# The last MLP group holds the last 384 tokens as they stand; the decays are normalised in pieces 1, 2, 1

## The chip, the cores and the metric

One core of a Trainium2 chip runs the whole kernel. The metric is the device time of one execution in microseconds (us), the median over runs.

## What is computed

Three stages follow one another. The first is a gated linear recurrence with a complex decay, for 2 x 8 heads of 768 steps and 48 channels:

```python
mag = np.sqrt(a_re * a_re + a_im * a_im)
scale = np.minimum(mag, 0.999) / (mag + 1e-06)
a_re_n, a_im_n = a_re * scale, a_im * scale
for t in range(S):                 # S_re, S_im: 48 x 48 per head
    S_re, S_im = a_re_n*S_re - a_im_n*S_im + outer(k[t], v[t]), a_re_n*S_im + a_im_n*S_re
    y[t] = q[t] @ S_re
```

Its output, 1,536 tokens of 384 values, goes to a mixture of 8 experts: each token goes to the expert with the largest logit, at most 384 tokens (the capacity) per expert, `y = relu(x @ w1[e]) @ w2[e]`, times the gate's probability. The third stage is an RMS-normalised gated MLP over all tokens with 1,536 hidden values: `out = (silu(xn @ w_gate) * (xn @ w_val)) @ w_out`. Every matrix product of the experts and the MLP is done as three products of the high and low halves of its operands.

## The kernel before

The kernel has no planner: each engine has its program written out by hand, in the order in which it runs, and waits on semaphores. SP (SyncE) issues the plain loads and most stores, POOL (GpSimd) the indirect transfers, ACT the stores of the expert outputs.

**Decays.** The decays lie as 128 partitions (head and chunk) of 96 steps and 48 channels, and are handled in four pieces of 24 steps (128x1152 values each). SP loads them first, the real and the imaginary half of each piece in turn (L316). For each piece DVE squares both halves (L840) and adds them (L844, `norm2`); ACT takes the root (L552), the logarithm (L556) and the exponential of its negative (L560), which gives an estimate of 1/mag; DVE refines that (L831, L832), forms the scale (L852) and multiplies both halves by it (L853; these four are `scale_a`). The squares of the fourth piece are made by ACT (L548). ACT goes through root, logarithm and exponential for pieces 0 and 1 together, then for 2 and 3. DVE's order is `norm2` of 0, 1, 2, `scale_a(0)`, `norm2(3)`, `scale_a` of 1, 2, 3. Then DVE multiplies the decays up over the steps (`multiply`, L873 to L879) and scales q (L896) and k (L907); TensorE turns them, and the chunks follow.

**Routing and ranks.** DVE computes each token's expert and its place there in 16 tiles of 96 tokens. After the first expert it writes for each token `entry` (the row of the expert output, the token's number, its gate), after the second its rank (L1244 to L1257): tokens that found no place come first, then the kept ones by expert. POOL writes the entries into `order_scratch` by rank with 16 indirect transfers (L499), and SP reads them back (L400). So the MLP takes the tokens in the order of their experts.

**Experts.** A loop over 8 experts loads w1 (into S1, L333) and w2 (S2, L338) one expert ahead, splits them on ACT and DVE, and runs the products on TensorE (L1509, L1553). ACT stores the outputs (L766) to `y_scratch`.

**MLP.** Four groups of 384 tokens, three tiles of 128 each. `fetch_y` (L468) gathers a group's rows from `y_scratch` by `order`. The first group reads rows of the first five experts alone, so that it can be fetched while the last ones run; POOL waits for all of w1 to be split, and for five experts' stores:

```python
            pool.wait_ge(s["w1_ready"], FT * E)
            pool.wait_ge(y_stored[0], 16 * MB * 4)
            pool.wait_ge(y_stored[1], 16 * MB * 3)
            fetch_y(0, 5 * CAP)
```

At the end of a group TensorE makes the output of each tile (L1595), DVE copies it out of PSUM into one of two buffers (L1275, `out_evac`), and POOL stores it to the tokens' rows of `out` with an indirect transfer (L521). SP waits for the last of these stores (L407); then all engines meet at the end of the program (L103).

Of the kernel before, what the change touches and what calls it, by code (L numbers as in the profile page):

```python
# [5 lines left out]
def gated_scan_moe_glu_kernel(  # L6
# [35 lines left out]
    ALU = mybir.AluOpType  # L42
# [37 lines left out]
    XN_BANK = (0, 1, 6)  # L80
    NYG = 2 * TO
    PC = F2 // (E // 2)
    TINY = 2.0 ** -100
# [19 lines left out]
    with ctx:  # L103
        def sb(name, shape, dt=fp32):
            return ctx.enter_context(nc.sbuf_tensor(name, shape, dt))

        def sem(name):
            return ctx.enter_context(nc.semaphore(name))
# [99 lines left out]
        tiny_bias, lift_bias = sb("tiny_bias", [P, 1]), sb("lift_bias", [P, 1])  # L208
        sign = sb("sign", [R, 1])
        before = sb("before", [P, P], bf16)  # L210
        ones = sb("ones", [P, P], bf16)
# [77 lines left out]
        yg_landed = [sem(f"yg_landed{i}") for i in range(NYG)]  # L289
        out_stored = [sem(f"out_stored{i}") for i in range(2)]  # L290

        def nth(i, n, per, k):
# [8 lines left out]
        LATE = NG // NPC // 2  # L301
        DVE_SQUARES = 3

# [6 lines left out]
        def _(sp):  # L310
# [93 lines left out]
            sp.dma_start(SO, moe2_w_out.rearrange("(t p) m -> p t m", p=P)).then_inc(s["wo_loaded"], 16)  # L404

            for n in range(2):
                sp.wait_ge(out_stored[n], 16 * NT // 2)  # L407

        @block.gpsimd
        def _(pool):  # L410
# [85 lines left out]
            pool.wait_ge(s["entry_ready"], 2)  # L496
            pool.wait_ge(s["rank_ready"], 1)
            for t in range(NX):
# [10 lines left out]
            pool.wait_ge(s["w1_ready"], FT * E)  # L509
            pool.wait_ge(y_stored[0], 16 * MB * 4)  # L510
            pool.wait_ge(y_stored[1], 16 * MB * 3)
            fetch_y(0, 5 * CAP)
            for n in range(2):
                pool.wait_ge(y_stored[n], MB * (16 + 16 * E // 2))
            fetch_y(1)
            for g in range(2, NTB):
                pool.wait_ge(s["xn_turned"], KM * (g - 1))
                fetch_y(g)
            for t in range(NT):
                pool.wait_ge(s["o_evac"], t + 1)  # L520
                pool.indirect_dma_start(  # L521
                    out=out, out_offset=bass.IndirectOffsetOnAxis(ap=order[:, t, 1:2], axis=0),
                    in_=OS[:, t % 2, :], in_offset=None,
                    bounds_check=NTOK - 1, oob_is_err=False).then_inc(out_stored[t % 2], 16)
# [4 lines left out]
        def _(act):  # L529
# [4 lines left out]
            def raw(half, p):  # L534
                return RAW[:, half, p * PS:(p + 1) * PS, :]
# [4 lines left out]
            def steps(u):  # L540
                return u.rearrange("p (i d) -> p i d", d=D)

            def squares(p):
                act.wait_ge(a_loaded[p], 32)
                for half in range(2):
                    act.activation(steps(MAG[:, p, half]), raw(half, p), ACT.Square).then_inc(s["squares_ready"], 1)  # L548

            def magnitude(p):  # L550
# [11 lines left out]
            act.wait_ge(s["consts_ready"], 3)  # L562
            for pair in range(0, NPC, 2):
                for step in (squares, magnitude, log, inverse):
                    for p in (pair, pair + 1):
                        if step is not squares or p >= DVE_SQUARES:
                            step(p)

# [241 lines left out]
        def _(dve):  # L810
# [15 lines left out]
            def steps(u):  # L826
                return u.rearrange("p (i d) -> p i d", d=D)
# [8 lines left out]
            def norm2(p):  # L836
                if p < DVE_SQUARES:
                    dve.wait_ge(a_loaded[p], 32)
                    for half in range(2):
                        link(dve.tensor_tensor(steps(MAG[:, p, half]), part(RAW[:, half], p),  # L840
                                               part(RAW[:, half], p), ALU.mult))
                else:
                    dve.wait_ge(s["squares_ready"], 2 * (p - DVE_SQUARES) + 2)
                dve.scalar_tensor_tensor(out=MAG[:, p, 0], in0=MAG[:, p, 0], scalar=TINY,  # L844
                                         in1=MAG[:, p, 1], op0=ALU.add, op1=ALU.add)\
                   .then_inc(s["norm2_ready"], 1)
# [8 lines left out]

            for p in range(DVE_SQUARES):
                norm2(p)
            scale_a(0)
            for p in range(DVE_SQUARES, NPC):
                norm2(p)  # L860
            scale_a(1)
# [161 lines left out]
            with dve.If(ok < 1):  # L1023
# [5 lines left out]
                with dve.Fori(0, NC) as c:  # L1029
# [19 lines left out]
                    with dve.Fori(0, C) as i:  # L1049
# [6 lines left out]
                        def step(ins):  # L1056
                            ins.then_inc(s["general_step"], 1)
# [184 lines left out]

            totals = run[:, :, NX - 1:NX].rearrange("p e t -> p (e t)")
            link(dve.tensor_scalar(split[:, 1], totals, float(CAP), None, ALU.min))  # L1244
# [11 lines left out]
            link(dve.tensor_tensor(lost_at, lost_at, pos, ALU.add))  # L1256
            dve.tensor_tensor(rank_i[:], lost_at, kept_at, ALU.add).then_inc(s["rank_ready"], 1)  # L1257

# [12 lines left out]
            def out_evac(n):  # L1271
                dve.wait_ge(s["o_done"], n + 1)
                if n >= 2:
                    dve.wait_ge(out_stored[n % 2], 16 * (n // 2))
                dve.tensor_copy(OS[:, n % 2, :], bank[6 + n % 2][:, 0:DM]).then_inc(s["o_evac"], 1)  # L1275

# [348 lines left out]
```

## Time and profile before

| | |
|---|---|
| runs | 652.18, 652.40, 652.99 us; median 652.4 |
| the profiled execution's own time | 652.98 us |
| its span in the trace | 651.2 us, so 1.8 us lie around it |
| TensorE matmul busy (PE) | 525.5 us, 81% |
| VectorE busy (DVE) | 403.3 us, 62% |
| ScalarE busy (ACT) | 261.5 us, 40% |
| GpSimd busy (POOL) | 64.4 us, 10% |
| granted TensorE clock, mean | 0.95 of 2.4 GHz |

The profile is one execution. Times in its rows are microseconds from the start of the span, and names with a q (SPq, POOLq) are an engine's sequencer, which issues DMAs and waits. L521 is a line of the kernel. In a timeline row the first number is the start, the second the duration; in brackets stands how long the engine had been idle before it and what ended that.

### The profile page before, as it was taken

How to read it: one execution, taken by the hardware profiler on the slowest of the kernel's cores; microseconds unless marked ns; L12 is line 12 of the kernel's file. 1: busy time of each engine (PE TensorE's matmuls, PEld its weight loads, DVE VectorE, ACT ScalarE, POOL GpSimd, SP SyncE). 2: the span in 40 equal slices, each digit the busy share in tenths (PEclk: the TensorE clock that was granted, in tenths of full speed). 3: DMA queues.
4: the chain of work that ended last, by engine and by line, in shares of the span. 5: the costliest groups of instructions: out<-in, count | busy, mean ns of one | idle time of the engine just before them, and what ended most of it. 6: DMA issues, size and time to landing. Idle time of an engine off the chain costs nothing.

```text
span 651.2 us, 9679 instructions
## 1 busy us (share of the span) xinstructions
PE 525.5 (81%) x3765; PEld 518.5 (80%) x3765; DVE 403.3 (62%) x695; ACT 261.5 (40%) x507; POOL 64.4 (10%) x85
## 2 busy tenths in 40 slices
PE   0049404139999995499999999999999999999995
PEld 0039404138999994499999999999999999999995
DVE  5799999997775775488968887565024313512320
ACT  2842126279211113166657667455025203502310
POOL 2000000000000000311671002111100010010001
PEclk9999997659999997599999999999999999999998
DMA  8990000114822301657799863511000010000000
GB/s 327 319 178 1 1 1 1 72 72 168 262 58 75 91 28 31 209 166 241 249 231 312 264 237 143 194 50 37 25 12 1 1 37 0 2 25 12 1 13 25
DMA packets 55500, 67.92 MB, mean 104 GB/s; under 512 B 27424, under 2 KB 44832, under 8 KB 54944
## 3 DMA queue, kind: packets, MB, share of 16 engines
q1 hardware_dynamic: 49280, 56.28, 28.6%
q0 software_dynamic: 3072, 7.89, 3.7%
q10 hardware_dynamic: 3104, 3.16, 1.4%
q8 instruction: 28, 0.46, 0.3%
q14 instruction: 16, 0.13, 0.1%
HBM read 53.14 MB, written 14.17 MB: 103 GB/s over the span
## 4 chain that ended last, share of the span: by engine, by line
PE 69%; DVE 5%; DMA 3%; ACT 1%; issue 1%; SPq 0%; POOLq 0%; DVEq 0%; ACTq 0%; POOL 0%
PE bank L1509 31%; PE bank L1595 12%; PE bank L1553 8%; PE bank L1381 3%; PE bank L1442 3%; PE bank L1415 3%; PE bank L1444 3%; PE bank L1314 3%; DMA S<-in_moe_w_dram 2%; PE bank L1427 1%; DMA arena<-x_scratch,src_i 1%; DVE arena L907 1%; PE bank L1518 1%; PE bank L1528 1%; ACT W L700 1%
## 5 line engine op out<-in xcount | busy, mean ns | idle before, releaser
L1290 DVE TENSOR_TENSOR HF<-arena,bank 128x384 f32<-128x384 f32 x48 | 26.6, 553 | 91.2 <-PE bank L1509 86.7
L1509 PE MATMUL bank<-XNT,WG 128*128 128x384 f32 x432 | 82.9, 335 | 0.0
L1509 PE MATMUL bank<-XNT,WV 128*128 128x384 f32 x432 | 82.6, 334 | 0.0
L791 ACT ACTIVATE arena<-bank 128x384 f32<-128x384 f32 x48 | 23.6, 492 | 134.6 <-PE bank L1509 134.6
L1314 PE MATMUL bank<-ident,arena 128*96 128x128 f32 x192 | 28.5, 323 | 58.5 <-DVE arena L896 58.5
L1509 PEld LDWEIGHTS bank<-XNT,WV 128*128 128x128 f32 x432 | 75.6, 188 | 0.0
L1595 PE MATMUL bank<-WO,HT 128*128 128x384 f32 x432 | 75.5, 334 | 0.0
L1509 PEld LDWEIGHTS bank<-XNT,WG 128*128 128x128 f32 x432 | 75.5, 188 | 0.0
L1595 PEld LDWEIGHTS bank<-WO,HT 128*128 128x128 f32 x432 | 74.9, 188 | 0.0
L1509 PE MATMUL bank<-XDT,W 128*128 128x256 f32 x576 | 73.0, 288 | 2.0 <-DVE XDT L1168 1.3
L1314 PEld LDWEIGHTS bank<-ident,arena 128*96 128x96 f32 x192 | 26.7, 153 | 60.0 <-DVE arena L896 32.8
L1509 PEld LDWEIGHTS bank<-XDT,W 128*128 128x128 f32 x576 | 72.2, 197 | 2.8 <-issue 2.8
L1553 PE MATMUL bank<-W,HT 128*128 128x384 f32 x384 | 68.8, 336 | 0.0
L1553 PEld LDWEIGHTS bank<-W,HT 128*128 128x128 f32 x384 | 66.3, 188 | 0.0
L1336 PE MATMUL bank<-ident,arena 96*104 96x96 f32 x64 | 13.5, 370 | 42.2 <-DMA arena<-in_moe_w_gate_dram 42.2
L1275 DVE COPY arena<-bank 128x384 f32<-128x384 f32 x12 | 6.7, 557 | 63.4 <-PE bank L1595 63.4
L1336 PEld LDWEIGHTS bank<-ident,arena 96*104 96x104 f32 x64 | 11.1, 226 | 42.2 <-issue 42.2
L749 ACT ACTIVATE W<-S 128x384 fp32r<-128x384 f32 x64 | 33.3, 521 | 26.8 <-DVE arena L1224 26.8
L1205 DVE TENSOR_TENSOR W<-S,W 128x384 fp32r<-128x384 f32 x64 | 35.3, 552 | 8.3 <-ACT W L749 8.2
L1442 PE MATMUL bank<-arena 96*96 96x56 f32 x256 | 39.9, 247 | 0.0
L1444 PE MATMUL bank<-arena 96*96 96x56 f32 x224 | 37.3, 248 | 0.0
L1161 DVE TENSOR_TENSOR W<-S,W 128x384 fp32r<-128x384 f32 x64 | 30.7, 550 | 3.4 <-ACT W L700 2.5
(182 smaller groups left out, 846.8 us busy)
## 6 DMA issues: line engine op xcount, KB each, us to landing
S<-in_moe_w_dram SPq DMA_DIRECT2D x32, 768.0 KB, 6.6
kh_scratch<-arena SPq DMA_DIRECT2D x4, 1152.0 KB, 4.2
arena<-kh_scratch SPq DMA_DIRECT2D x6, 576.0 KB, 4.9
y_scratch<-arena ACTq DMA_DIRECT2D x16, 192.0 KB, 5.6
arena<-in_a_re_dram SPq DMA_DIRECT2D x4, 576.0 KB, 7.4
arena<-in_a_im_dram SPq DMA_DIRECT2D x4, 576.0 KB, 8.6
arena<-in_q_dram SPq DMA_DIRECT2D x4, 576.0 KB, 13.5
arena<-in_k_dram SPq DMA_DIRECT2D x4, 576.0 KB, 17.1
```

Source lines behind the costliest of these rows:

```text
L749: act.activation(W2[:, 0, f, :], S2[:, f, :], ACT.Copy).then_inc(s["w2_high"], 1)
L791: act.activation(SG[:, f % 2, :], bank[2 + f % 2][:, 0:TB], ACT.Silu)\
L1161: dve.tensor_tensor(W1[:, 1, :, fs], S1[:, :, fs], W1[:, 0, :, fs].bitcast(fp32), ALU.subtract).then_inc(s["w1_ready"], 1)
L1205: dve.tensor_tensor(W2[:, 1, f, :], S2[:, f, :], W2[:, 0, f, :].bitcast(fp32), ALU.subtract).then_inc(s["w2_ready"], 1)
L1290: dve.tensor_tensor(HF[:, f % 2, :], SG[:, f % 2, :], bank[4 + f % 2][:, 0:TB], ALU.mult)\
L1314: last = pe.transpose(bank[slot % 6][0:R, j * P:(j + 1) * P], src_b[:, g * TG + j].rearrange("p r d -> p (r d)"), ident[:])
L1336: last = pe.transpose(bank[g % 2][0:D + DW, j * C:(j + 1) * C], flat_v[:, at:at + D + DW], ident[0:C, 0:C])
L1442: last = pe.matmul(y, PR[:, c % 2, n, :], VVc[:, n, c, :], start=True, stop=(c == 0))
L1444: last = pe.matmul(y, QTc[:, n, c, :], ST[:, c % 2, n, :], start=False, stop=True)
L1509: last = pe.matmul(to, l, r, start=(n == 0), stop=(n == len(steps) - 1))
L1553: done = pe.matmul(bank[4 + j][:, 0:DM], HT[:, a, f, j * P:(j + 1) * P], W2[:, b, f, :], start=(f == 0 and k == 0), stop=(f == FT - 1 and ...
L1595: last = pe.matmul(bank[6 + n % 2][:, 0:DM], HT2[:, a, f, t * P:(t + 1) * P], WO[:, b, f, :], start=(f == 0 and k == 0), stop=(f == FT2 - ...
```

## The change

Three edits that hang together, and one by itself.

The last 384 tokens (4 of the 16 tiles of 96, one MLP group) are no longer ranked: their rank is their own number, and the other 1,152 are ranked among themselves. So the last group's rows of `out` are plain, and SP stores its three tiles with direct transfers; POOL keeps the indirect stores of the nine others. As fewer tokens are ranked, the first group can hold tokens of the first six experts, and its fetch waits for six experts' stores and reads six experts' rows.

By itself stands the order in which the decays are normalised: ACT makes the squares of piece 1 instead of piece 3, loads the table of the root with a small activation ahead of the data, and takes root, logarithm and exponential for piece 0, then for pieces 1 and 2, then for piece 3.

```diff
--- before.py
+++ after.py
@@ -79,6 +79,10 @@
     XN_AT = 10
     XN_BANK = (0, 1, 6)
     NYG = 2 * TO
+    TR = NT - TO
+    NR = NX - TB // C
+    EARLY = 6
+    assert NTOK - TB - (E - EARLY) * CAP >= TB
     PC = F2 // (E // 2)
     TINY = 2.0 ** -100
     SAFE = 1e-28
@@ -207,6 +211,7 @@
         swap_r = sb("swap_r", [R, R], f32r)
         tiny_bias, lift_bias = sb("tiny_bias", [P, 1]), sb("lift_bias", [P, 1])
         sign = sb("sign", [R, 1])
+        early = sb("early", [P, 1])
         before = sb("before", [P, P], bf16)
         ones = sb("ones", [P, P], bf16)
         slot_no = sb("slot_no", [P, MW], bf16)
@@ -288,6 +293,7 @@
         y_stored = [sem(f"y_stored{i}") for i in range(2)]
         yg_landed = [sem(f"yg_landed{i}") for i in range(NYG)]
         out_stored = [sem(f"out_stored{i}") for i in range(2)]
+        out_last = [sem(f"out_last{i}") for i in range(2)]
 
         def nth(i, n, per, k):
 
@@ -299,7 +305,6 @@
 
         SC_BANK = (1, 2, 7)
         LATE = NG // NPC // 2
-        DVE_SQUARES = 3
 
 
         PIECE_DONE = [2 * (JB - 1) + 2 * ((p + 1) * NB // NPC - 1) for p in range(NPC)]
@@ -403,8 +408,12 @@
             sp.wait_ge(s["w2_ready"], FT * E)
             sp.dma_start(SO, moe2_w_out.rearrange("(t p) m -> p t m", p=P)).then_inc(s["wo_loaded"], 16)
 
+            for t in range(TR, NT):
+                sp.wait_ge(s["o_evac"], t + 1)
+                sp.dma_start(out[t * P:(t + 1) * P, :], OS[:, t % 2, :]).then_inc(out_last[t % 2], 16)
             for n in range(2):
-                sp.wait_ge(out_stored[n], 16 * NT // 2)
+                sp.wait_ge(out_stored[n], 16 * len(range(n, TR, 2)))
+                sp.wait_ge(out_last[n], 16 * len(range(TR + (TR + n) % 2, NT, 2)))
 
         @block.gpsimd
         def _(pool):
@@ -494,7 +503,7 @@
             for e in range(2, 5):
                 fetch_x(e)
             pool.wait_ge(s["entry_ready"], 2)
-            pool.wait_ge(s["rank_ready"], 1)
+            pool.wait_ge(s["rank_ready"], 2)
             for t in range(NX):
                 pool.indirect_dma_start(
                     out=order_dram, out_offset=bass.IndirectOffsetOnAxis(ap=rank_i[:, t:t + 1], axis=0),
@@ -507,16 +516,16 @@
             pool.wait_ge(s["order_loaded"], 16)
             pool.wait_ge(s["y_cleared"], 16)
             pool.wait_ge(s["w1_ready"], FT * E)
-            pool.wait_ge(y_stored[0], 16 * MB * 4)
-            pool.wait_ge(y_stored[1], 16 * MB * 3)
-            fetch_y(0, 5 * CAP)
+            for n in range(2):
+                pool.wait_ge(y_stored[n], 16 * MB * (1 + EARLY // 2))
+            fetch_y(0, EARLY * CAP)
             for n in range(2):
                 pool.wait_ge(y_stored[n], MB * (16 + 16 * E // 2))
             fetch_y(1)
             for g in range(2, NTB):
                 pool.wait_ge(s["xn_turned"], KM * (g - 1))
                 fetch_y(g)
-            for t in range(NT):
+            for t in range(TR):
                 pool.wait_ge(s["o_evac"], t + 1)
                 pool.indirect_dma_start(
                     out=out, out_offset=bass.IndirectOffsetOnAxis(ap=order[:, t, 1:2], axis=0),
@@ -542,11 +551,6 @@
 
 
 
-            def squares(p):
-                act.wait_ge(a_loaded[p], 32)
-                for half in range(2):
-                    act.activation(steps(MAG[:, p, half]), raw(half, p), ACT.Square).then_inc(s["squares_ready"], 1)
-
             def magnitude(p):
                 act.wait_ge(s["norm2_ready"], p + 1)
                 act.activation(MAG[:, p, 1], MAG[:, p, 0], ACT.Sqrt).then_inc(s["mag_ready"], 1)
@@ -560,11 +564,14 @@
                 act.activation(MAG[:, p, 0], MAG[:, p, 0], ACT.Exp, scale=-1.0).then_inc(s["mag_inverse"], 1)
 
             act.wait_ge(s["consts_ready"], 3)
-            for pair in range(0, NPC, 2):
-                for step in (squares, magnitude, log, inverse):
-                    for p in (pair, pair + 1):
-                        if step is not squares or p >= DVE_SQUARES:
-                            step(p)
+            act.activation(early[:], tiny_bias[:, 0:1], ACT.Sqrt)
+            act.wait_ge(a_loaded[1], 32)
+            for half in range(2):
+                act.activation(steps(MAG[:, 1, half]), raw(half, 1), ACT.Square).then_inc(s["squares_ready"], 1)
+            for pieces in ((0,), (1, 2), (3,)):
+                for step in (magnitude, log, inverse):
+                    for p in pieces:
+                        step(p)
 
 
             for g in range(NV // TG):
@@ -834,13 +841,13 @@
 
 
             def norm2(p):
-                if p < DVE_SQUARES:
-                    dve.wait_ge(a_loaded[p], 32)
+                dve.wait_ge(a_loaded[p], 32)
+                if p == 1:
+                    dve.wait_ge(s["squares_ready"], 2)
+                else:
                     for half in range(2):
                         link(dve.tensor_tensor(steps(MAG[:, p, half]), part(RAW[:, half], p),
                                                part(RAW[:, half], p), ALU.mult))
-                else:
-                    dve.wait_ge(s["squares_ready"], 2 * (p - DVE_SQUARES) + 2)
                 dve.scalar_tensor_tensor(out=MAG[:, p, 0], in0=MAG[:, p, 0], scalar=TINY,
                                          in1=MAG[:, p, 1], op0=ALU.add, op1=ALU.add)\
                    .then_inc(s["norm2_ready"], 1)
@@ -853,11 +860,10 @@
                 dve.tensor_tensor(part(A, p), RAW[:, :, p * PS:(p + 1) * PS, :].rearrange("p r i d -> p i r d"),
                                   both(steps(u)), ALU.mult).then_inc(s["a_scaled"], 1)
 
-            for p in range(DVE_SQUARES):
+            for p in range(NPC - 1):
                 norm2(p)
             scale_a(0)
-            for p in range(DVE_SQUARES, NPC):
-                norm2(p)
+            norm2(NPC - 1)
             scale_a(1)
             scale_a(2)
             scale_a(3)
@@ -1240,7 +1246,7 @@
             expert(0, 1)
 
 
-            totals = run[:, :, NX - 1:NX].rearrange("p e t -> p (e t)")
+            totals = run[:, :, NR - 1:NR].rearrange("p e t -> p (e t)")
             link(dve.tensor_scalar(split[:, 1], totals, float(CAP), None, ALU.min))
             link(dve.tensor_tensor(split[:, 0], totals, split[:, 1], ALU.subtract))
             flat = "p w e -> p (w e)"
@@ -1254,7 +1260,9 @@
             link(dve.tensor_tensor(kept_at, kept_at, lost_at, ALU.subtract))
             link(dve.tensor_tensor(kept_at, kept_at, keep, ALU.mult))
             link(dve.tensor_tensor(lost_at, lost_at, pos, ALU.add))
-            dve.tensor_tensor(rank_i[:], lost_at, kept_at, ALU.add).then_inc(s["rank_ready"], 1)
+            dve.tensor_copy(rank_i[:, NR:NX], entry[:, NR:NX, 1]).then_inc(s["rank_ready"], 1)
+            dve.tensor_tensor(rank_i[:, 0:NR], lost_at[:, 0:NR], kept_at[:, 0:NR], ALU.add)\
+               .then_inc(s["rank_ready"], 1)
 
             with dve.Fori(1, E // 2 - 1) as i:
                 expert(i, 0)
@@ -1270,8 +1278,10 @@
 
             def out_evac(n):
                 dve.wait_ge(s["o_done"], n + 1)
-                if n >= 2:
+                if 2 <= n < TR + 2:
                     dve.wait_ge(out_stored[n % 2], 16 * (n // 2))
+                if n >= TR + 2:
+                    dve.wait_ge(out_last[n % 2], 16 * len(range(TR + (TR + n) % 2, n, 2)))
                 dve.tensor_copy(OS[:, n % 2, :], bank[6 + n % 2][:, 0:DM]).then_inc(s["o_evac"], 1)
 
             def wo_low(n):
```

## Rows read from the trace of the kernel before

**Rows 1.** Busy time by stretch: PE, PEld, DVE, ACT, POOL, then clock, DMA share, GB/s.
```profile
51.00:140.00 89.00, 30.64 (x187) 29.71 (x185) 86.17 (x92) 32.68 (x43) 0.00 (x0) 0.82 0.07 27
...
416.00:644.00 228.00, 227.97 (x1323) 227.00 (x1321) 71.64 (x148) 67.31 (x137) 19.85 (x20) 1.00 0.06 20
```

**Rows 2.** Timeline of the decays, DVE and ACT.
```profile
6.51 2.75 DVE L840 TENSOR_TENSOR arena<-arena 128x1152 f32<-128x1152 f32 x2 [6.51 <-DMA arena<-in_a_im_dram]
...
10.58 2.74 DVE L840 TENSOR_TENSOR arena<-arena 128x1152 f32<-128x1152 f32 x2
10.74 1.28 ACT L552 ACT_TABLE_LOAD   x1 [10.74 <-DVE arena L844]
...
12.03 1.16 ACT L552 ACTIVATE arena<-arena 128x1152 f32<-128x1152 f32 x1
...
17.22 2.40 ACT L556 ACTIVATE arena<-arena,tiny_bias 128x1152 f32<-128x1152 f32 x2
...
20.93 2.22 ACT L560 ACTIVATE arena<-arena 128x1152 f32<-128x1152 f32 x2
22.13 1.36 DVE L831 SCALAR_TENSOR_TENSOR arena<-arena 128x1152 f32<-128x1152 f32 x1 [3.36 <-ACT arena L560]
23.05 2.20 ACT L548 ACTIVATE arena<-arena 128x1152 f32<-128x1152 f32 x2
...
28.78 1.35 DVE L844 SCALAR_TENSOR_TENSOR arena<-arena 128x1152 f32<-128x1152 f32 x1
30.05 1.35 DVE L831 SCALAR_TENSOR_TENSOR arena<-arena 128x1152 f32<-128x1152 f32 x1
...
37.55 1.36 DVE L831 SCALAR_TENSOR_TENSOR arena<-arena 128x1152 f32<-128x1152 f32 x1 [0.77 <-ACT arena L560]
...
50.96 1.36 DVE L873 TENSOR_TENSOR arena<-arena 128x1152 f32<-128x1152 f32 x1
```

**Rows 3.** Timeline of ACT at the last expert: a root's table, a square, a root.
```profile
398.96 1.28 ACT L745 ACT_TABLE_LOAD   x1 [4.39 <-DVE arena L1224]
...
403.76 0.63 ACT L729 ACTIVATE arena<-arena,order 128x384 f32<-128x384 f32 x1
...
408.49 0.20 ACT L734 ACTIVATE arena<-arena 128x3 f32<-128x3 f32 x1 [0.76 <-DVE arena L1182]
```

**Rows 4.** DMA issues, us to landing: imaginary halves of pieces 1 (2.19), 2 (3.45).
```profile
arena<-in_a_im_dram SPq DMA_DIRECT2D x1, 576.0 KB, 7.8
...
arena<-in_a_im_dram SPq DMA_DIRECT2D x1, 576.0 KB, 9.5
```

**Rows 5.** Timeline: the rank's last instruction.
```profile
312.13 0.17 DVE L1257 TENSOR_TENSOR rank_i<-arena 96x16 int32<-96x16 f32 x1
```

**Rows 6.** Chain that ended last, a weight load; DMA issues, all loads of that kind.
```profile
328.13 13.21 DMA S<-in_moe_w_dram
...
S<-in_moe_w_dram SPq DMA_DIRECT2D x32, 768.0 KB, 6.6
```

**Rows 7.** DMA issues: the sixth expert's last store (issued 381.11); timeline: first gather.
```profile
y_scratch<-arena ACTq DMA_DIRECT2D x1, 192.0 KB, 5.7
...
395.57 1.27 POOL L468 DMA_INDIRECT arena<-y_scratch,order  x1 [38.12 <-DVE W L1161]
```

**Rows 8.** Timeline of the end.
```profile
644.01 0.56 DVE L1275 COPY arena<-bank 128x384 f32<-128x384 f32 x1 [5.69 <-PE bank L1595]
645.36 0.98 POOL L521 DMA_INDIRECT out_dram<-arena,order  x1 [5.26 <-DVE arena L1275]
```

**Rows 9.** Line L103, end of program: ns min/median/max, first and last start.
```profile
L103 POOLq DRAIN  x1: 5861/5861/5861, 645.1 to 645.1; - x1
...
L103 SPq DRAIN  x1: 7/7/7, 648.2 to 648.2; - x1
```

**Rows 10.** Stores' landing: line L521 (POOL, out), then line L766 (ACT, y_scratch).
```profile
DMA to landing us min/median/max: 2.6/2.6/2.6
...
DMA to landing us min/median/max: 1.9/5.6/8.5
```

## The prediction

> **What bounds the kernel now.** I read the busy time by stretch first, because the average over the span hides that the bound changes. From 51 to 140 us DVE is busy 86.17 of 89 us and TensorE 30.64; from 416 to 644 us TensorE is busy 227.97 of 228 us [rows 1]. So a microsecond that DVE saves before 51 us moves everything behind it, and a microsecond in the middle of the MLP can't be had by this change. That leaves three places: the decays ahead of 51 us, a few instructions in the ranks, and what stands behind the last matmul.
>
> The timeline of the decays comes next. DVE starts when the first piece has landed, at 6.51, and begins the prefix at 50.96 [rows 2]. Between the two it stands still twice for ACT's exponential: 3.36 us before 22.13 and 0.77 us before 37.55, 4.13 us in all [rows 2]. That is all that a new order can win, for the change leaves DVE the same work: six squares, four additions, four `scale_a`.
>
> Last I read the end. The copy of the last tile ends at 644.57 (644.01 + 0.56) [rows 8]. POOL's store starts at 645.36 and lands 2.6 us later, about 647.96 [rows 8, 10]; SP goes through its own drain at 648.2 [rows 9]. Yet the span ends at 651.2. What fills the gap is the POOL drain: it begins at 645.1 and takes 5.86 us, to 651.0 [rows 9]. So the store's landing isn't what the end waits for; the queue that issued it is.
>
> **The change part by part: the decays.** I walk the new order with durations from the same rows. DVE does `norm2(0)` as before, 4.07 us from 6.51 to 10.58 [rows 2]. Piece 1 now waits for ACT's squares. Its imaginary half lands at 2.19 + 7.8 = 9.99 [rows 4]; two squares take ACT 2.20 [rows 2], so to about 12.2. DVE's addition alone takes 1.27 (28.78 to 30.05) [rows 2]: it stands still 1.7 us, and is done at 13.5. The second piece's last half is there at 3.45 + 9.5 = 12.95 [rows 4], so `norm2(2)` takes its 4.07, to 17.6. Meanwhile ACT does the root of piece 0 (1.16), loads a table (1.28), takes one logarithm (half of 2.40), loads a table (1.28) and takes one exponential, from whose start DVE follows after 1.20 (20.93 to 22.13) [rows 2]: 12.2 + 1.16 + 1.28 + 1.2 + 1.28 + 1.2, with some 0.1 of gaps, is 18.4. DVE stands still 0.8 us more. The root needs no table at that point: the early activation loaded it while the data was on its way, and a square leaves a root's table in place (a load at 398.96, a square at 403.76, a root at 408.49 with no load between) [rows 3].
>
> From 18.4 DVE is never short. `scale_a(0)` takes 6.65 (22.13 to 28.78) [rows 2], to 25.05; `norm2(3)`, now with its squares, 4.07, to 29.1. ACT's second round from 18.3 (load, two roots, load, two logarithms, load, one exponential: three loads of 1.28, 2.3, 2.40, 1.2) is done at 28.1, a cover of 1.0 us. The third round, for piece 3 alone, ends about 36.6 and is wanted at 42.5. Two `scale_a` of 6.73 (30.05 to 36.78) [rows 2] reach 42.5 and a third 49.2. So 1.7 us of 4.13 come back, because 1.7 and 0.8 us of new waits replace the old ones. From below: none of it, if the data of piece 1 lands 1.7 us later, since each microsecond there is one of DVE's; from above 4.13. I take 1.7, the sum of the rows. The three added table loads (nine for six) cost nothing as long as the 1.0 us of cover stands; without it ACT's round sets the start of `scale_a(1)`, one for one.
>
> Here a page of the Trainium skill speaks against the change. In these rows a load costs 1.28 us and the next activation starts 0.01 us behind it, 12.03 after 10.74 + 1.28 [rows 2]. ScalarE: Activation LUTs, section "Table sets: the hidden batching unit", says to batch calls by table set and not by function, and the section on what a load costs puts a switch at about 2.66 us with a drain. By that figure, as an estimate, the first `scale_a` would start at 21.2, the second at 35 and the prefix at 55, 4 us later than now, for a time of about 652.7; by the rows it starts at 49.2. The trace shows no such drain, so I keep its 1.28.
>
> **The ranks.** One small copy is added on DVE in front of the last rank instruction, in a stretch where TensorE's next products wait on DVE. The rank instruction takes 0.17 [rows 5]; I take +0.2 us for the copy with its gap, between 0 and 0.4. POOL then waits for two counts instead of one, at the same place; the 16 indirect transfers stay 16, with the same bytes. Behind them in POOL's queue stand the gathers of the sixth to eighth expert's tokens, delayed by the same 0.2.
>
> **The first gather.** It now waits for the sixth expert's stores. The last of them is issued at 381.11 and lands 5.7 us later, at 386.8 [rows 7]; the gather starts at 395.57, held by the split of w1 [rows 7]. The cover is 8.8 us, so I cost this at nothing; if it were gone, TensorE would wait for the first normalised tokens behind the last expert. The last group's rows now lie scattered over `y_scratch`; that gather runs a whole group ahead.
>
> **The end.** The last three tiles go through SP, which by then has issued its last load and has nothing queued but the final waits. A direct store of the same size (192 KB, L766) lands in 1.9 us at best, 5.6 in the median [rows 10]; the median is taken beside weight loads, of which none is left here, so 1.9 is the row that is nearest. SP issues about 0.1 us behind the copy: 644.67 + 1.9 = 646.6; SP's drain 0.2 later, as before, and the span's end 0.2 behind that: 647.0. POOL's last store is now that of the ninth tile, over 50 us earlier, and its 5.86 us of drain run beside the last group. That is 4.2 us. With an issue as slow as POOL's (0.8) and its landing (2.6) the end is at 648.4, a gain of 2.8; above 4.4 nothing remains to win.
>
> A second page would make the drain no term at all. The rows have 7 ns for SP's drain and 5,861 ns for POOL's [rows 9]. The Trainium skill, VectorE: DVE Perf Modes, section "The DRAIN you can't avoid", calls the drains of pre- and postamble a constant of some 12 ns on all engines. By that only the landing could shrink; the row contradicts it for POOL.
>
> **The sum.** −1.7 + 0.2 − 4.2 = −5.7 us. The profiled execution took 652.98, 0.6 over the median of 652.4, so it goes to 647.3 and the median to 646.7.
>
> **Rivals.** *The decay part gives nothing.* Piece 1 lands late on the new path, or ACT's second round loses its cover. For it: three loads more, and a square that now waits for a DMA. Against: the rows leave 1.0 us. Time 652.4 + 0.2 − 4.2 = 648.4.
>
> *The end's wait follows the store.* POOL's drain ends 3.0 us after the landing (651.0 against 647.96). If that is not POOL's bookkeeping but a wait on the written data that any queue would meet, SP ends at 646.6 + 3.0 + 0.2 = 649.8, and only 1.4 us are won: 652.4 − 1.7 + 0.2 − 1.4 = 649.5. Against: SP's drains are 7 ns, though it was not behind a fresh store then.
>
> *A switch of table costs 2.66 us:* about 652.7, no change; against it stands the gap of 0.01 us.
>
> *Slower.* The place is the weight load at 328.13, which takes 13.21 us beside the rank transfers where 6.6 is the median of its kind [rows 6]. The last four rank transfers, which run inside it, now write 12-byte entries to consecutive rows. If that doubles the load once more, 13.2 us are added, and the time is 652.4 − 5.7 + 13.2 = 659.9; it decides from 7 us on (5.7 to undo, 1.3 for 0.2%). Against: packets and bytes are the same, and within a tile the old ranks already ran in consecutive stretches, one per expert.
>
> **How the numbers follow.** The forecast has a chance of 0.77, no gain in the decays 0.10, the wait that follows the store 0.08, the dear table 0.02, slower 0.03. All but the last two are more than 0.2% (1.3 us, about what a measurement of this kernel can tell from no change) below 652.4: faster 0.95, same 0.02, slower 0.03. The forecast's own range is 645.4 to 648.0: the decays may win 1 us more if piece 1 lands early, the end loses up to 1.4 by the bounds above, and executions differ by 0.8. TensorE's granted clock is 0.82 of full in the stretch behind the decays [rows 1]; where it returns may move a few tenths with the shift, inside that range. Reaching up to the first rival, 645.4 to 648.5 holds some 85%, less the tails of each.
>
> **What would show it.** In the profile of the changed kernel: the first L831 at about 18.4 and the first L873 at 49.2; DVE idle of 1.7 and 0.8 us, ended by ACT's square and exponential; nine table loads of 1.28 there. POOL's drain starting near 590 and gone from the end; the last store on SP landing in about 1.9 us; 2.4 us from the last copy to the end of the span in place of 6.6. I am wrong if SP's drain or another engine's takes over the 3 us, if the first L831 comes after 20, or if the weight load near 328 grows.

## The result and the profile after

The changed kernel takes 645.84 us in the median of its runs (644.65 to 646.34), the kernel before 652.4 (652.18 to 653.31): a ratio of 0.9893, interval 0.9879 to 0.9907. That is 6.6 us less; 5.7 were forecast. The profiled execution took 646.34 us with a span of 644.6, against 652.98 and 651.2. One execution of the kernel before, timed beside the second four experiments, took 2925.61 us and is left out of every median.

Where the 6.6 us of span came from can be cut at two marks. The prefix (the multiplying up of the decays over the steps) begins 1.97 us earlier (50.96 [rows 2] to 48.99), and the last copy ends 2.35 us earlier (644.57 [rows 8] to 642.22). From that copy to the end of the span it took 6.63 us and takes 2.38, so 4.25 us were won there. What lies between the marks gave 0.38 us more than the decays put in; that is less than two executions of one kernel differ there (below).

First the decays, in the timeline of the changed kernel (start, duration, engine, line; in brackets the idle time before it and what ended that):

```profile
1.86 1.28 ACT L567 ACT_TABLE_LOAD   x1 [1.86 <-issue]
...
6.44 2.75 DVE L849 TENSOR_TENSOR arena<-arena 128x1152 f32<-128x1152 f32 x2 [6.44 <-DMA arena<-in_a_im_dram]
...
9.89 2.22 ACT L570 ACTIVATE arena<-arena 128x1152 f32<-128x1152 f32 x2 [6.53 <-DMA arena<-in_a_im_dram]
...
12.01 1.15 ACT L556 ACTIVATE arena<-arena 128x1152 f32<-128x1152 f32 x1
12.21 1.36 DVE L851 SCALAR_TENSOR_TENSOR arena<-arena 128x1152 f32<-128x1152 f32 x1 [1.62 <-ACT arena L570]
...
18.23 1.36 DVE L838 SCALAR_TENSOR_TENSOR arena<-arena 128x1152 f32<-128x1152 f32 x1 [0.61 <-ACT arena L564]
...
26.75 2.22 ACT L564 ACTIVATE arena<-arena 128x1152 f32<-128x1152 f32 x2
...
28.94 1.35 DVE L838 SCALAR_TENSOR_TENSOR arena<-arena 128x1152 f32<-128x1152 f32 x1
...
42.23 1.35 DVE L838 SCALAR_TENSOR_TENSOR arena<-arena 128x1152 f32<-128x1152 f32 x1
...
48.99 1.36 DVE L879 TENSOR_TENSOR arena<-arena 128x1152 f32<-128x1152 f32 x1
```

The table is there at 3.14, before any data. ACT squares piece 1 from 9.89 and goes on to the root at 12.01 with no load. DVE stands still 1.62 us for those squares and 0.61 us for the first exponential, and then no more: the refinements at 28.94 and 42.23 follow without idle. The two waits of [rows 2], 4.13 us together, have become two of 2.23 together.

The ranks, from the same view:

```profile
310.40 0.17 DVE L1263 COPY rank_i<-entry 96x4 int32<-96x4 int32 x1
310.48 0.16 DVE L1264 TENSOR_TENSOR rank_i<-arena 96x12 int32<-96x12 f32 x1
...
310.60 0.56 DVE L1211 TENSOR_TENSOR W<-S,W 128x384 fp32r<-128x384 f32 x1
```

The copy starts at 310.40 and the rank instruction 0.08 us behind it, and is followed at 0.12; the single instruction of [rows 5] was followed at 0.20.

The end, in the timeline of the changed kernel:

```profile
641.66 0.56 DVE L1285 COPY arena<-bank 128x384 f32<-128x384 f32 x1 [5.69 <-PE bank L1605]
642.25 0.33 SPq L413 DMA_DIRECT2D out_dram<-arena  x1
```

The drains at the end of its program, a DRAIN instruction that each engine runs behind its last work (nanoseconds min/median/max, first and last start):

```profile
L107 POOLq DRAIN  x1: 5616/5616/5616, 586.6 to 586.6; - x1
...
L107 SPq DRAIN  x1: 7/7/7, 644.4 to 644.4; - x1
```

The landing of the stores of line L413:

```profile
DMA to landing us min/median/max: 1.9/1.9/1.9
```

SP issues the last store 0.03 us behind the copy, it lands in 1.9 us, and SP reaches its drain at 644.4. POOL's drain takes 5.62 us, 0.25 less than in [rows 9], but it starts at 586.6, behind the ninth tile's store, and lies beside the last group's products.

### The profile page after: what moved, and what is told of

Its sections match the earlier page's. It is cut to its first block, busy times and chain, and to the rows that moved or that the text cites. A ratio compares the mean times of both kernels' runs of the same rounds, so it can differ in the third digit from the quotient of the medians.

```text
span 644.6 us, 9682 instructions
## 1 busy us (share of the span) xinstructions
PE 525.1 (81%) x3765; PEld 516.8 (80%) x3765; DVE 404.1 (63%) x696; ACT 265.7 (41%) x511; POOL 61.2 (9%) x82
## 4 chain that ended last, share of the span: by engine, by line
PE 73%; DVE 4%; ACT 3%; DMA 1%; issue 1%; DVEq 0%; POOL 0%; POOLq 0%; ACTq 0%
PE bank L1519 34%; PE bank L1605 12%; PE bank L1563 10%; PE bank L1391 3%; PE bank L1452 3%; PE bank L1425 3%; PE bank L1454 3%; PE bank L1324 1%; ACT arena L610 1%; DMA arena<-x_scratch,src_i 1%; PE bank L1437 1%; PE bank L1528 1%; DVE arena L913 1%; PE bank L1538 1%; PE bank L1479 0%
## 5 line engine op out<-in xcount | busy, mean ns | idle before, releaser
L1324 PEld LDWEIGHTS bank<-ident,arena 128*96 128x96 f32 x192 | 24.9, 148 | 59.8 <-DVE arena L902 32.4
L1211 DVE TENSOR_TENSOR W<-S,W 128x384 fp32r<-128x384 f32 x64 | 35.5, 555 | 8.3 <-ACT W L756 8.3
L1452 PEld LDWEIGHTS bank<-arena 96*96 96x96 f32 x256 | 31.3, 165 | 0.6
## 6 DMA issues: line engine op xcount, KB each, us to landing
arena<-in_q_dram SPq DMA_DIRECT2D x4, 576.0 KB, 13.6
```

The costliest lines, as they stand in the source:

```text
L1211: dve.tensor_tensor(W2[:, 1, f, :], S2[:, f, :], W2[:, 0, f, :].bitcast(fp32), ALU.subtract).then_inc(s["w2_ready"], 1)
L1324: last = pe.transpose(bank[slot % 6][0:R, j * P:(j + 1) * P], src_b[:, g * TG + j].rearrange("p r d -> p (r d)"), ident[:])
L1452: last = pe.matmul(y, PR[:, c % 2, n, :], VVc[:, n, c, :], start=True, stop=(c == 0))
```

## The experiments

Each kernel was timed beside the kernel before on the same chip; in the first four the latter took 652.04 us in the median, in the next four 652.31, in the last two 651.75.

**The end alone.**

```diff
-            for pieces in ((0,), (1, 2), (3,)):
+            for pair in range(0, NPC, 2):
...
-            act.activation(early[:], tiny_bias[:, 0:1], ACT.Sqrt)
```

(not shown: which engine squares which piece, and DVE's order, are those of before too)

> The change without its part in the decays (old order of pieces, no early table load). Theory: the end wins 4.2 us because POOL's drain no longer stands behind the last store; the rank copy costs 0.1: about 648.2 us, with 2.4 us from the last copy to the end of the span. Rival (the ranks moved the weight load beside them): 0.5 to 0.8 us less than that, about 647.5, with the weight load issued near 327 landing in under 13 us and TensorE's idle of 0.38 us behind it gone. If that gain is only one execution against another, the load takes 13 us again.

Measured: 647.18 us, ratio 0.992 (0.9901 to 0.9938), 4.9 us less than before. The prefix's first row in its timeline:

```profile
51.12 1.36 DVE L882 TENSOR_TENSOR arena<-arena 128x1152 f32<-128x1152 f32 x1
```

Its drains at the end of the program (ns min/median/max, first and last start):

```profile
L107 POOLq DRAIN  x1: 5614/5614/5614, 588.8 to 588.8; - x1
...
L107 SPq DRAIN  x1: 7/7/7, 646.6 to 646.6; - x1
```

The prefix is where it was, POOL's drain is off the end, and from the last copy (644.41) to the end of the span (646.8) it takes 2.4 us. The kernel wins 0.7 us more than the 4.2 of the end, but the interval (4.0 to 6.5 us) holds both. The rival's signs are there: the load issued at 328.59 takes 11.9 us, and the idle of 0.38 us is gone. The profiles of the kernels with the old ranks show the same signs (below), so they don't speak for the ranks.

**The decays alone.**

```diff
-            for t in range(TR, NT):
-                sp.wait_ge(s["o_evac"], t + 1)
-                sp.dma_start(out[t * P:(t + 1) * P, :], OS[:, t % 2, :]).then_inc(out_last[t % 2], 16)
...
+            for t in range(NT):
+                pool.wait_ge(s["o_evac"], t + 1)
```

(against the changed kernel; not shown: the ranks and the first gather are those of before too)

> The part in the decays alone; ranks, gathers and stores are those of before. Theory: the prefix starts at 49.0 in place of 50.96 and everything behind is earlier by as much: 652.4 - 1.9 = 650.5 us, with 6.6 us from the last copy to the end of the span and POOL's drain of 5.9 us in it. Rival (something behind the decays takes the gain back, such as TensorE's clock returning at a fixed time): 651.2 to 652.4. Rival (the ranks moved the weight load): the load beside the rank transfers takes 13 us here as before.

Measured: 650.15 us, ratio 0.997 (0.9959 to 0.9982), 1.9 us less than before. The prefix's first row in its timeline:

```profile
48.93 1.36 DVE L870 TENSOR_TENSOR arena<-arena 128x1152 f32<-128x1152 f32 x1
```

Its drains at the end of the program (ns min/median/max, first and last start):

```profile
L103 POOLq DRAIN  x1: 5859/5859/5859, 643.4 to 643.4; - x1
```

What DVE wins ahead of the prefix (50.96 to 48.93) arrives at the end (1.9 us, with an interval of 1.2 to 2.7), and POOL's drain still closes the program. The two parts add up within their intervals: 4.9 + 1.9 = 6.8 against 6.6 for both. The ranks here are those of before, and yet the weight load issued at 325.28 takes 12.4 us and TensorE has no second stop at the fifth expert.

**All stores on POOL, the last group unranked.**

```diff
-            for t in range(TR):
+            for t in range(NT):
                 pool.wait_ge(s["o_evac"], t + 1)
...
-                sp.dma_start(out[t * P:(t + 1) * P, :], OS[:, t % 2, :]).then_inc(out_last[t % 2], 16)
```

> The changed kernel, but all twelve output tiles are stored by POOL with indirect transfers, as before; the ranks of the last 384 tokens stay plain. Theory (it is the queue that issues the last store): the end is as before, POOL's drain of 5.9 us ends last, 6.6 us behind the last copy, and the time is 645.9 + 4.2 = 650.1 us. Rival (scattered rows made the store or the drain slow, and rows in order mend it): 2.4 to 4 us behind the last copy, 646 to 647.5 us.

Measured: 650.67 us, ratio 0.9968 (0.9953 to 0.9983). The last copy in its timeline:

```profile
641.85 0.56 DVE L1278 COPY arena<-bank 128x384 f32<-128x384 f32 x1 [5.69 <-PE bank L1598]
```

Its drains at the end of the program (ns min/median/max, first and last start):

```profile
L107 POOLq DRAIN  x1: 5859/5859/5859, 643.0 to 643.0; - x1
```

The rows of `out` are in order, and yet the drain ends at 648.9 and the span at 649.1, 6.7 us behind the copy. Rows in order win nothing; without SP's store the unranked group has no effect at the end.

**SP stores the last tile alone.**

```diff
-    TR = NT - TO
+    TR = NT - 1
```

> The changed kernel, but SP stores only the very last tile; POOL stores the other eleven with indirect transfers. Theory (POOL's drain takes its 5.9 us from its own last store on): POOL's drain begins near 636.6 and is over near 642.5, before SP's store has landed at 644; the time is that of the changed kernel, 645.9 us, within 0.4. Rival (the drain waits for any store under way, or for the queue's idle time): the drain ends 3 us behind SP's landing and the time is 648.5 or more.

Measured: 645.78 us, ratio 0.9904 (0.9885 to 0.9923), the time of the changed kernel. POOL's last store in its timeline, then the drains at its end:

```profile
635.67 0.98 POOL L530 DMA_INDIRECT out_dram<-arena,order  x1 [5.26 <-DVE arena L1285]
```

```profile
L107 POOLq DRAIN  x1: 5777/5777/5777, 635.4 to 635.4; - x1
...
L107 SPq DRAIN  x1: 7/7/7, 643.3 to 643.3; - x1
```

POOL's drain runs from 635.4 to 641.2 and is over 2.1 us before SP's. So one tile would have been enough: the drain counts from POOL's own last store and doesn't wait for SP's.

**POOL stores the last group directly.**

```diff
+            for t in range(TR, NT):
+                pool.wait_ge(s["o_evac"], t + 1)
+                pool.dma_start(out[t * P:(t + 1) * P, :], OS[:, t % 2, :]).then_inc(out_last[t % 2], 16)
```

(and SP's three stores taken out)

> The changed kernel, but POOL stores the last three tiles, directly and not by an index. Theory (the drain goes with POOL's queue): POOL's drain of 5.6 to 5.9 us ends last again, about 6.2 to 6.6 us behind the last copy, 649.7 to 650.1 us. Rival (the drain is the price of the indirect form): the drain is short or over early, 2.4 to 3.2 us behind the last copy, 645.8 to 646.7 us.

Measured: 649.72 us, ratio 0.996 (0.9948 to 0.9973). The last store in its timeline:

```profile
642.75 0.54 POOL L533 DMA_DIRECT2D out_dram<-arena  x1 [5.67 <-DVE arena L1285]
```

Its drains at the end of the program (ns min/median/max, first and last start):

```profile
L107 POOLq DRAIN  x1: 5216/5216/5216, 642.7 to 642.7; - x1
```

And the landing of the stores of its line L533:

```profile
DMA to landing us min/median/max: 2.1/2.2/2.2
```

The direct form lands 0.4 us sooner than the indirect one (2.2 against 2.6 [rows 10]), but the drain follows: it ends at 647.9, 3.0 us behind the landing (642.75 + 2.2), as it was 3.0 us behind it before. It belongs to POOL's queue, not to the index. The span ends 5.7 us behind the last copy, where 6.2 to 6.6 were expected: the direct store starts 0.3 us behind the copy and occupies POOL for 0.54 us, the indirect one 0.8 us behind it and for 0.98 [rows 8].

**Without the early table load.**

```diff
-            act.activation(early[:], tiny_bias[:, 0:1], ACT.Sqrt)
```

> The changed kernel without the small activation that loads the root's table ahead of the data. Theory: the load of 1.28 us now stands on ACT's path to the first scale, in front of or behind the squares of piece 1; the first refinement starts at 19.5 in place of 18.23, the prefix at 50.3, and the time is 1.3 us more, 647.1 us. Rival (DVE has slack there, the data sets it): the prefix stays at 49.0 and the time within 0.4 of the changed kernel.

Measured: 648.74 us, ratio 0.9953 (0.9937 to 0.9968), 3.0 us over the changed kernel run beside it (645.72). The theory had the place and less than half the size. Its timeline:

```profile
9.99 1.28 ACT L569 ACT_TABLE_LOAD   x1 [9.99 <-DMA arena<-in_a_im_dram]
11.29 2.21 ACT L569 ACTIVATE arena<-arena 128x1152 f32<-128x1152 f32 x2
...
13.52 1.28 ACT L556 ACT_TABLE_LOAD   x1
13.61 1.36 DVE L850 SCALAR_TENSOR_TENSOR arena<-arena 128x1152 f32<-128x1152 f32 x1 [2.97 <-ACT arena L569]
...
21.05 1.36 DVE L837 SCALAR_TENSOR_TENSOR arena<-arena 128x1152 f32<-128x1152 f32 x1 [2.03 <-ACT arena L564]
...
51.82 1.36 DVE L878 TENSOR_TENSOR arena<-arena 128x1152 f32<-128x1152 f32 x1
```

There are two loads, one in front of the squares and one behind them: with no root ahead of it the square has a table loaded, and the root then has another loaded. DVE stands still 2.97 and 2.03 us, and the prefix starts at 51.82, later than in the kernel before. Without this one small activation the new order would have lost 0.9 us at the prefix.

**ACT squares piece 3, late.**

```diff
-            act.wait_ge(a_loaded[1], 32)
-            for half in range(2):
-                act.activation(steps(MAG[:, 1, half]), raw(half, 1), ACT.Square).then_inc(s["squares_ready"], 1)
             for pieces in ((0,), (1, 2), (3,)):
+                if 3 in pieces:
+                    act.wait_ge(a_loaded[3], 32)
+                    for half in range(2):
+                        act.activation(steps(MAG[:, 3, half]), raw(half, 3), ACT.Square).then_inc(s["squares_ready"], 1)
...
-                if p == 1:
+                if p == 3:
...
-            norm2(NPC - 1)
             scale_a(1)
+            norm2(NPC - 1)
             scale_a(2)
```

> The changed kernel, but ACT makes the squares of piece 3 instead of piece 1, between its second and its third round, and DVE adds them after the second piece's scaling. Theory (DVE's 2.2 us of waits are all that is left): DVE squares piece 1 with no wait, waits about 1.3 us for the exponential of piece 1 near 26.7, and the prefix starts at 48.1, 0.9 earlier than in the changed kernel: 645.0 us. Rival (ACT's third round comes too late for the last piece): DVE waits there too, and the prefix starts at 49 or later, 645.9 us or more.

Measured: 644.81 us (644.49 to 645.2), ratio 0.9887 (0.987 to 0.9905), the lowest median of all. Its timeline:

```profile
18.45 1.35 DVE L839 SCALAR_TENSOR_TENSOR arena<-arena 128x1152 f32<-128x1152 f32 x1
...
26.42 1.36 DVE L839 SCALAR_TENSOR_TENSOR arena<-arena 128x1152 f32<-128x1152 f32 x1 [1.24 <-ACT arena L564]
27.34 2.20 ACT L572 ACTIVATE arena<-arena 128x1152 f32<-128x1152 f32 x2
...
33.07 1.35 DVE L852 SCALAR_TENSOR_TENSOR arena<-arena 128x1152 f32<-128x1152 f32 x1
...
47.75 1.36 DVE L880 TENSOR_TENSOR arena<-arena 128x1152 f32<-128x1152 f32 x1
```

DVE has one wait left, 1.24 us for the exponential of piece 1, and the prefix starts at 47.75. The median is 0.9 us below that of the changed kernel run beside it, and the prefix is 1.2 to 1.5 us earlier than in its two profiles, of which 0.16 is an earlier landing of the first data; the runs of the two overlap, so that the order of the times rests on the traces. ACT's squares are on piece 3 here, as in the kernel before. So what wins in the decays is the order 1, 2, 1 with the early load; the move of the squares to piece 1 gave part of that away.

**The changed kernel again, and the kernel before again.** No edit.

> The changed kernel once more, to stand beside the others on their chip and to see what moves from one execution to another. Theory: 645 to 646.5 us; the prefix at 49.0; what differs from its first profile lies at the first expert's gather, where TensorE waited 0.45 to 2.1 us in the profiles so far, and at the weight load beside the rank transfers.

Measured: 645.72 us (644.6 to 647.63), ratio 0.9902 (0.9882 to 0.9921). The prefix's first row, and TensorE's row behind the first expert's second gather, in this profile's timeline:

```profile
49.21 1.36 DVE L879 TENSOR_TENSOR arena<-arena 128x1152 f32<-128x1152 f32 x1
...
267.92 0.90 PE L1528 MATMUL bank<-ident,arena 128*128 128x128 f32 x3 [1.38 <-DMA arena<-x_scratch,src_i]
```

> The kernel before, profiled a second time. Theory (the slow weight load beside the rank transfers, with TensorE's second idle of 0.38 us, belonged to that one execution): the prefix at 51.0, 6.6 us from the last copy to the end of the span, a time of 651 to 653 us, and TensorE's idle at the start of the fifth expert is gone. Rival (it belongs to the kernel before): the load takes 13 us again and TensorE stands still for 0.38 us there.

Measured: 651.29 us, a single run; the prefix begins at 50.92. TensorE's row in the timeline of this second profile of the kernel before:

```profile
268.25 0.90 PE L1518 MATMUL bank<-ident,arena 128*128 128x128 f32 x3 [0.47 <-DMA arena<-x_scratch,src_i]
```

Its drains at the end of the program (ns min/median/max, first and last start):

```profile
L103 POOLq DRAIN  x1: 5859/5859/5859, 643.5 to 643.5; - x1
```

TensorE waits 1.38 and 0.47 us at the same place; over all profiles of this study that wait runs from 0.25 to 2.11 us, whatever the kernel. In the kernel before's first profile TensorE stopped once more, inside the fifth expert (its timeline):

```profile
349.20 4.54 PE L1509 MATMUL bank<-XDT,W 128*128 128x256 f32 x36 [0.38 <-DVE HT L1208]
```

No later profile has that row, neither that of the same kernel nor those with its ranks. In the second profile of the kernel before, the weight loads there take at most 10.3 us. So neither belongs to the kernel before; a load of 13.6 us turned up with the new ranks (all stores on POOL). From the prefix to the end of the last copy it took 593.6 and 592.0 us in the two profiles of the kernel before, and 593.2 and 594.3 in those of the changed one.

**The early table load alone, in the old order.**

```diff
             act.wait_ge(s["consts_ready"], 3)
+            act.activation(early[:], tiny_bias[:, 0:1], ACT.Sqrt)
             for pair in range(0, NPC, 2):
```

> The kernel before with the early activation alone, which loads the root's table ahead of the data. Theory: nothing is won in the old order, for the root of piece 0 ends 1.28 us earlier but ACT then waits for the root of piece 1, whose input comes at 14.7; the first refinement starts at 22.1 as before and the prefix at 51.0: 652.2 us, within 0.5. Rival (the load alone is what the change saves): the prefix comes 1.3 us or more earlier, 650.9 us or less.

Measured: 651.69 us, ratio 0.9999 (0.9989 to 1.0008). Its timeline:

```profile
10.59 1.16 ACT L553 ACTIVATE arena<-arena 128x1152 f32<-128x1152 f32 x1 [7.23 <-DVE arena L846]
...
14.64 1.16 ACT L553 ACTIVATE arena<-arena 128x1152 f32<-128x1152 f32 x1 [2.90 <-DVE arena L846]
...
22.03 1.36 DVE L833 SCALAR_TENSOR_TENSOR arena<-arena 128x1152 f32<-128x1152 f32 x1 [3.36 <-ACT arena L561]
...
50.87 1.36 DVE L875 TENSOR_TENSOR arena<-arena 128x1152 f32<-128x1152 f32 x1
```

The first root starts 1.4 us earlier, and ACT then waits 2.90 us for piece 1: the refinement at 22.03 and its 3.36 us of idle are those of [rows 2]. The early load is worth nothing in the old order and 2.8 us of the prefix in the new.

## Why the prediction was right

**The bound** was read stage by stage, and held: DVE's gain before the prefix came out at the end of the program (the run with the decays alone, 2.0 us at the prefix in its trace and 1.9 in its time), because DVE up to 140 us and TensorE from 416 us have no slack.

**The decays** were put at −1.7 and gave −1.97. The two new waits were worked out as 1.7 and 0.8 us; they are 1.62 and 0.61. The cover of the second round, 1.0 us by the working, is what was left: the exponential of piece 1 starts at 26.75, so by the 1.20 us to its follower DVE could have gone on at 27.95, and it came at 28.94. The third round was over 5 us before its use. So three loads more cost nothing, against the rival of the dear table switch: a load took 1.28 us in every row and the next activation began 0.01 us behind it. The Trainium skill, ScalarE: Activation LUTs, section "Table sets: the hidden batching unit", asks for batching by set; here the order with nine loads beat the one with six by 2.0 us at the prefix, since what counted was when the first piece was ready, and the added loads lay where ACT had time. The run without the early load shows where they do cost: in the one place with no cover they took 2.8 us.

**The ranks** were put at +0.2, the wrong size: 0.12 + 0.08 us against 0.20, so nothing. The rank instruction doesn't wait for the copy and starts 0.08 us behind it; the linked ones ahead of them follow one another at 0.2 us.

**The first gather** was put at nothing and cost nothing: the sixth expert's last store lands at 384.71 and the gather starts at 393.24, a cover of 8.5 us; the products of the MLP run without a gap in both kernels.

**The end** was put at −4.2 and gave −4.25, for the reason given: POOL's drain, not the store's landing, ended the program. The runs bound it from each side: with the plain group on POOL by index 6.7 us are back, with a direct store on POOL 5.7 us, with a single tile on SP 2.4. The rival that any queue would meet the wait was wrong: SP's drain takes 7 ns behind a store that has just landed. The Trainium skill, VectorE: DVE Perf Modes, section "The DRAIN you can't avoid", has the boilerplate drains of preamble and postamble at some 12 ns on all engines. SP's 7 ns agree with that; POOL's took 5.2 to 5.9 us in every profile, and TensorE's 3.3. These drains carry a line of the kernel, so the page may not mean them.

**The sum** was −5.7, to 647.3 for the profiled execution; it took 646.34, and the median, 645.84, lies near the lower end of the range. Of the 0.9 us between them the decays are 0.3 and the ranks 0.2. The rest, some 0.4, can't be put down to one row: TensorE's row at 349.20 was in the profile that the sum was made against and in no other, but the way from the prefix to the last copy differs by more than that between two executions of one kernel. The slower rival's weight load doubled in none of the runs: of the loads there whose landing the traces show, the longest later one took 13.6 us (all stores on POOL) against 13.21, and ACT waited for them 2.52 us in the first profile, and at most 1.56 in any later one.

What POOL's drain does was not settled by these runs, but its length follows a count. It is 5.86 us in every profile in which POOL issued 56 indirect transfers in the whole program, 5.78 with 55 (the last tile on SP) and 5.61 to 5.62 with 53 (three tiles on SP): 0.08 us less for each transfer. It ends 4.66, 4.57 and 4.41 us behind the end of POOL's last store row, and 4.66 for 53 indirect transfers and three direct ones. As an estimate from these, 0.083 us for each of 56 transfers is 4.65 us, the whole of it. So the drain may be work for every transfer that POOL has issued, and not a wait for the last landing; no run varied their number by itself.

## What to carry to other kernels

Look at what runs between the last result and the end of the span, queue by queue: a queue that drains slowly should get its last store early, and one tile on another queue can be enough. When an engine alternates between tables, weigh each load by what the engine would do in its place: a first piece by itself can pay for more loads, if the first table is in place before the data.

## What was not expected

POOL's drain ends 3.0 us behind the landing of POOL's last store, for the indirect and the direct form alike, and doesn't wait for SP; where POOL issued fewer transfers it ended sooner, 2.8 us behind the landing in the changed kernel. In these traces a square behind a root needed no load, but alone it got a table that the root didn't share, so that leaving out one activation of 0.20 us put two loads on the path to the first scale and cost 2.8 us of the prefix.
